# Local attention and two expert layers: sums, exponentials and normalising one place later, turning three places behind, q and k loaded ahead of v

**Trace summary.** One profiled execution on the slowest core, in us unless ns is written; L12 is line 12 of the kernel. 1 busy time (PEld: TensorE's weight loads), 2 busy tenths in 40 slices (PEclk: granted clock), 3 DMA queues, 4 the chain that ended last, 5 costly groups with the idle time before them and its releaser, 6 DMA issues.

```text
span 812.5 us, 15472 instructions
## 1 busy us (share of the span) xinstructions
PE 745.4 (92%) x4867; PEld 613.7 (76%) x4868; DVE 492.9 (61%) x937; ACT 333.3 (41%) x430; POOL 195.6 (24%) x241
## 2 busy tenths in 40 slices
PE   2698889888999999999999988999999999999993
PEld 1477778678788887888877867678888888888883
DVE  4776776627966988879897876821426423455210
ACT  1244444434534644446452532022636535556221
POOL 4557373411011111111211100101112112221211
PEclk9998777967999999999999998989999999999997
DMA  9964312281861644537464430431345642561110
GB/s 260 267 181 113 106 59 80 91 326 43 320 262 41 213 174 142 179 118 228 161 238 152 150 130 13 162 99 53 140 141 173 209 142 72 207 209 73 39 39 17
DMA packets 46583, 118.26 MB, mean 146 GB/s; under 512 B 5943, under 2 KB 5943, under 8 KB 45840
## 3 DMA queue, kind: packets, MB, share of 16 engines
q1 hardware_dynamic: 35552, 88.32, 33.2%
q0 software_dynamic: 7200, 22.55, 8.0%
q10 hardware_dynamic: 3792, 6.87, 2.2%
HBM read 100.68 MB, written 18.09 MB: 146 GB/s over the span
## 4 chain that ended last, share of the span: by engine, by line
PE 61%; DVE 19%; issue 9%; ACT 3%; POOL 3%; DVEq 2%; DMA 1%; SPq 0%; POOLq 0%; ACTq 0%
PE psum L1150 15%; PE psum L1122 14%; PE psum L1128 8%; PE psum L1155 7%; PE psum L1137 3%; DVE w_lo L731 3%; DVE psum L889 2%; PE psum L1108 2%; PE psum L1053 2%; POOL prob L380 2%; PE psum L1046 2%; PE psum L1028 1%; DMA qT<-in_q_cols 1%; DVE l_now L889 1%; PE psum L1170 1%
## 5 line engine op out<-in xcount | busy, mean ns | idle before, releaser
L731 DVE TENSOR_TENSOR w_lo<-staged,w_hi 128x1024 f32 (+1 forms) x128 | 148.1, 1220 | 25.7 <-issue 23.0
L1150 PE MATMUL psum<-w_hi,hid_hi 128*128 128x512 f32 x352 | 141.7, 402 | 4.5 <-ACT hid_hi L592 2.9
L1122 PE MATMUL psum<-w_hi,x_hi 128*128 128x512 f32 x352 | 143.1, 407 | 1.6 <-ACT x_hi L571 1.6
L1122 PE MATMUL psum<-w_lo,x_hi 128*128 128x512 f32 x352 | 140.6, 399 | 0.0
L878 DVE TENSOR_TENSOR hid_lo<-psum,hid_hi 128x1024 fp32r<-128x1024 f32 x44 | 53.8, 1223 | 141.1 <-ACT hid_hi L592 141.1
L1150 PE MATMUL psum<-w_lo,hid_hi 128*128 128x512 f32 x352 | 137.9, 392 | 0.0
L542 ACT ACTIVATE w_hi<-staged 128x1024 f32 (+1 forms) x128 | 124.7, 1048 | 4.1 <-issue 3.7
L565 ACT ACTIVATE y_sb<-psum,gate_list 128x512 f32<-128x512 f32 x44 | 30.3, 689 | 203.6 <-PE psum L1155 200.6
L889 DVE CUSTOM_DVE_ANT_0 psum<-y_sb,wg 128x512 f32<-128x512 f32 x168 | 109.9, 728 | 0.0
L1128 PE MATMUL psum<-w_hi,x_lo 128*128 128x512 f32 x352 | 90.0, 398 | 3.4 <-DVE x_lo L872 3.4
L1155 PE MATMUL psum<-w_hi,hid_lo 128*128 128x512 f32 x352 | 87.1, 389 | 0.0
(11 more groups left out here) (170 smaller groups left out, 945.1 us busy)
## 6 DMA issues: line engine op xcount, KB each, us to landing
staged<-in_moe_w SPq DMA_DIRECT2D x128, 512.0 KB, 5.4
y_rows<-y_sb POOLq DMA_DIRECT2D x22, 256.0 KB, 4.7
v_win<-in_v_rows SPq DMA_DIRECT2D x36, 140.0 KB
staged<-in_v_rows SPq DMA_DIRECT2D x8, 576.0 KB
x_rows<-x_out ACTq DMA_DIRECT2D x18, 256.0 KB, 2.7
kT<-in_k_cols SPq DMA_DIRECT2D x3, 1164.0 KB, 13.8
qT<-in_q_cols SPq DMA_DIRECT2D x3, 1152.0 KB, 16.5
wg<-in_w_gate_t ACTq DMA_DIRECT2D x1, 2048.0 KB, 10.5
```

Of the source, the lines that this page charges most:

```text
L731: w.tensor_tensor(w_lo[:, at], staged[:, c * PIECE:(c + 1) * PIECE], w_hi[:, at].bitcast(F32), ALU.subtract).then_inc(lo_done[half], 1)
L1122: m.matmul(psum[:, c, :], x_hi[:, i, :], wt[:, o:o + 512], start=(i == 0 and wt is w_hi), stop=False)
L1150: m.matmul(psum[:, 5, :], hid_hi[:, i, :], wt[:, o:o + DM], start=(i == 0 and wt is w_hi), stop=False)
```

**Old kernel.**

| | before |
|---|---|
| median of 3 runs | 808.87 us (806.44 to 815.70) |
| profiled execution, its span | 814.17 us, 812.5 us |
| busy in the span: TensorE, VectorE, ACT, POOL | 745.4, 492.9, 333.3, 195.6 us |
| first step of the routing on VectorE (L751) starts | 185.50 us |
| loads in the first slice of 20 us | 260 GB/s |
| VectorE waits for ACT's exponential of a local unit, 40 to 185 us | 31.3 us, 17 times |

**Task.**

```python
def sm_attn(qq, kk, vv):
    s = scale * np.matmul(qq, kk.transpose(0, 1, 3, 2))
    s = s - np.max(s, axis=-1, keepdims=True)
    a = np.exp(s)
    a = a / (np.sum(a, axis=-1, keepdims=True) + 1e-09)
    return np.matmul(a, vv)
# q, k, v: (4, 8, 576, 64) f32; q_d, k_d, v_d: means over 4 rows
out_up = np.repeat(sm_attn(q_d, k_d, v_d), 4, axis=2)
mask = np.abs(pos[:, None] - pos[None, :]) < 4
out_local = sm_attn(q, k, v)      # with scores outside mask set to -1e9
x = (out_up + out_local) as (2304, 512)
for each of two layers:           # 8 experts, 512 -> 1024 -> 512
    e_idx = argmax(x @ w_gate)
    x = gate_w * (relu(x @ w1[e_idx]) @ w2[e_idx])   # layer 1 has an output gate too
```

**Patch.** The ring of score buffers grows from three to four (prob, dprob and their maxima and sums). In place k, VectorE takes the maxima of unit k and then the sums of unit k-1; ACT takes the exponentials of k-1, ahead of its copies out of PSUM; POOL shifts unit k and normalises k-1. The turning moves from k-2 to k-3, and what follows it moves by one as well. All q and k of batch 0 are loaded ahead of its v. The v of batch 0 is summed by VectorE in place 2 and no longer by POOL; the constant tables are made ahead of the first unit and no longer in place 2. In the diff, which is cut, the renaming of `% 3` to `% RING` in further lines, the new semaphore `counted` and the waits that it replaces are left out.

```diff
+RING, TURN = 4, 3
-        self.slots = range(self.n + 5)
+        self.slots = range(self.n + TURN + 3)
-        for b, slots in enumerate(((0, 1, 2), (4, 5, 6), (11, 12, 13), (19, 20, 21))):
+        for b, slots in ((1, (4, 5, 6)), (2, (11, 12, 13)), (3, (19, 20, 21))):
-        prob = [sb_early(f"prob{i}", [P, H, KS + 1]) for i in range(3)]
+        prob = [sb_early(f"prob{i}", [P, H, KS + 1]) for i in range(RING)]
...
 # SyncE
             load_qk(0, slice(1, 2), qk_first[1])
-            load_v4(0)
             load_qk(0, slice(2, 3), qk_first[2])
             load_qk(0, slice(3, 4), qk_first[3])
+            load_v4(0)
...
             for slot in order.slots:
+                if slot == 2:
+                    load_v4(1)
+                    load_qk(2, slice(0, HP), qk_in[2])
 # POOL
+            g.iota(iota_i[:, :], [[1, P]], base=0, channel_multiplier=0).then_inc(counted, 1)
+            g.iota(from_row_i[:, :], [[0, 1]], base=0, channel_multiplier=1).then_inc(counted, 1)
...
             for k in order.slots:
                 if order.unit(k, "local"):
                     shift(k)
+                if order.unit(k - 1):
+                    normalise(k - 1)
                 if k in order.v_steps:
                     sum_v(*order.v_steps[k])
-                if order.unit(k):
-                    normalise(k)
 # ACT
             for k in order.slots:
-                if order.unit(k - 5, "local"):
-                    logits_out(order.units[k - 5][1])
-                if order.unit(k - 2):
-                    probs_out(k - 2)
-                if order.unit(k - 4, "local"):
-                    rows_out(order.units[k - 4][1])
-                if order.unit(k - 3, "pooled"):
-                    pooled_out(k - 3)
-                if order.unit(k):
-                    exps(k)
+                if order.unit(k - TURN - 3, "local"):
+                    logits_out(order.units[k - TURN - 3][1])
+                if order.unit(k - 1):
+                    exps(k - 1)
+                if order.unit(k - TURN):
+                    probs_out(k - TURN)
+                if order.unit(k - TURN - 2, "local"):
+                    rows_out(order.units[k - TURN - 2][1])
+                if order.unit(k - TURN - 1, "pooled"):
+                    pooled_out(k - TURN - 1)
 # VectorE
+            def sum_first_v():
+                total = v_sum[:, 0, :, :]
+                dve.wait_ge(v4_in, 32)
+                chain.link(w.tensor_tensor(total, v4[:, :, 0, :], v4[:, :, 1, :], ALU.add))
+                chain.link(w.tensor_tensor(total, total, v4[:, :, 2, :], ALU.add))
+                w.tensor_tensor(total, total, v4[:, :, 3, :], ALU.add).then_inc(v_pooled, 1)
...
-                if k >= 3:
-                    dve.wait_ge(bank_full, k - 2)
+                if k >= RING:
+                    dve.wait_ge(bank_full, k - RING + 1)
...
-            dve.wait_ge(consts, 6)
+            dve.wait_ge(consts, 2 * RING)
+            tables()
             pool_pair(0, 0)
             pool_pair(0, 1)
             for k in order.slots:
-                if k == 2:
-                    tables()
                 if order.unit(k):
                     maxima(k)
-                if order.unit(k - 3, "local"):
-                    add_pooled(k - 3)
-                if order.unit(k):
-                    sums(k)
+                if order.unit(k - 1):
+                    sums(k - 1)
+                if order.unit(k - TURN - 1, "local"):
+                    add_pooled(k - TURN - 1)
                 if order.unit(k + 2, "pooled"):
                     pool_pair(*order.units[k + 2][1:])
+                if k == 2:
+                    sum_first_v()
 # TensorE
             for k in order.slots:
                 if order.unit(k):
                     scores(k)
-                if order.unit(k - 5, "local"):
-                    gate_logits(order.units[k - 5][1])
-                if order.unit(k - 2):
-                    turn_probs(k - 2)
-                if order.unit(k - 4, "local"):
-                    rows(order.units[k - 4][1], k - 4)
-                if order.unit(k - 3):
-                    times_v(k - 3)
+                if order.unit(k - TURN - 3, "local"):
+                    gate_logits(order.units[k - TURN - 3][1])
+                if order.unit(k - TURN):
+                    turn_probs(k - TURN)
+                if order.unit(k - TURN - 2, "local"):
+                    rows(order.units[k - TURN - 2][1], k - TURN - 2)
+                if order.unit(k - TURN - 1):
+                    times_v(k - TURN - 1)
```

More of the change, by code:

```diff
@@ L160, in attention_moe @@
         dprobT = [buf[:, 0:4 * SD].rearrange("p (s c n) -> p s c n", s=2, c=2) for buf in turned]
-        dprob = [sb_early(f"dprob{i}", [HALF, 2, 2, SD + 1]) for i in range(3)]
+        dprob = [sb_early(f"dprob{i}", [HALF, 2, 2, SD + 1]) for i in range(RING)]
         d_out = sb_early("d_out", [P, HP, N // FACTOR])
         xT = [sb_early(f"xT{i}", [P, HP, P]) for i in range(3)]
[L164 to L167, removed]
+        row_max = sb_early("row_max", [P, RING, H])
+        row_sum = sb_early("row_sum", [P, RING, H])
+        dmax = sb_early("dmax", [HALF, RING, 2, 2])
+        dsum = sb_early("dsum", [HALF, RING, 2, 2])
         mask_hi = sb_early("mask_hi", [P, KS])
@@ L209, in attention_moe @@
          s_exp, s_inv, s_norm, bank_full, bank_read, pv, out_read, x_ev, x_tr, x_copy,
-         l_mm, l_copy, cleared, ident_done, band_done) = [sem(n) for n in (
+         l_mm, l_copy, cleared, counted, ident_done, band_done) = [sem(n) for n in (
              "consts tok_table wg_in v4_in pooled v_part v_pooled scored s_read shifted_in "
              "s_exp s_inv s_norm bank_full bank_read pv out_read x_ev x_tr x_copy "
-             "l_mm l_copy cleared ident_done band_done").split()]
+             "l_mm l_copy cleared counted ident_done band_done").split()]
         (shifted, exp_done, z_ready, z_done, hot_ready, ranked, meta_ready, pairs_ready, row_ready, pairs_listed,
@@ L372, in _ @@
             last.then_inc(tok_table, 1)
-            g.iota(iota_i[:, :], [[1, P]], base=0, channel_multiplier=0).then_inc(tok_table, 1)
-            g.iota(from_row_i[:, :], [[0, 1]], base=0, channel_multiplier=1).then_inc(tok_table, 1)
             def shift(k):
                 pool.wait_ge(s_read, k + 1)
-                g.tensor_tensor(prob[k % 3][:, :, 0:KS], prob[k % 3][:, :, 0:KS],
-                                row_max[:, k % 3, :].unsqueeze(2).to_broadcast([P, H, KS]),
+                g.tensor_tensor(prob[k % RING][:, :, 0:KS], prob[k % RING][:, :, 0:KS],
+                                row_max[:, k % RING, :].unsqueeze(2).to_broadcast([P, H, KS]),
                                 ALU.subtract).then_inc(shifted_in, 1)
@@ L386, in normalise @@
                 if order.unit(k, "local"):
-                    g.tensor_tensor(prob[k % 3][:, :, 0:KS], prob[k % 3][:, :, 0:KS],
-                                    row_sum[:, k % 3, :].unsqueeze(2).to_broadcast([P, H, KS]),
+                    g.tensor_tensor(prob[k % RING][:, :, 0:KS], prob[k % RING][:, :, 0:KS],
+                                    row_sum[:, k % RING, :].unsqueeze(2).to_broadcast([P, H, KS]),
                                     ALU.mult).then_inc(s_norm, 1)
                 else:
-                    g.tensor_tensor(dprob[k % 3][:, :, :, 0:SD], dprob[k % 3][:, :, :, 0:SD],
-                                    dsum[:, k % 3, :, :].unsqueeze(3).to_broadcast([HALF, 2, 2, SD]),
+                    g.tensor_tensor(dprob[k % RING][:, :, :, 0:SD], dprob[k % RING][:, :, :, 0:SD],
+                                    dsum[:, k % RING, :, :].unsqueeze(3).to_broadcast([HALF, 2, 2, SD]),
                                     ALU.mult).then_inc(s_norm, 1)
@@ L403, in sum_v @@
                 else:
-                    pool.wait_ge(v_part, b * (FACTOR - 2) + f - 1)
+                    pool.wait_ge(v_part, (b - 1) * (FACTOR - 2) + f - 1)
                     g.tensor_tensor(total, total, part, ALU.add).then_inc(v_part if f < FACTOR - 1 else v_pooled, 1)
@@ L517, in exps @@
                     act.wait_ge(shifted_in, k + 1 - order.n_pooled[k])
-                    a.activation(prob[k % 3][:, :, 0:KS], prob[k % 3][:, :, 0:KS], ACT.Exp,
+                    a.activation(prob[k % RING][:, :, 0:KS], prob[k % RING][:, :, 0:KS], ACT.Exp,
                                  scale=SCALE).then_inc(s_exp, 1)
                 else:
-                    a.activation(dprob[k % 3][:, :, :, 0:SD], dprob[k % 3][:, :, :, 0:SD], ACT.Exp,
+                    a.activation(dprob[k % RING][:, :, :, 0:SD], dprob[k % RING][:, :, :, 0:SD], ACT.Exp,
                                  scale=SCALE / FACTOR ** 2).then_inc(s_exp, 1)
             for k in order.slots:
-                if order.unit(k - 5, "local"):
-                    logits_out(order.units[k - 5][1])
-                if order.unit(k - 2):
-                    probs_out(k - 2)
```

(35 more changed lines are left out.)

**Predicted.** The prediction took VectorE to set attention's pace, with TensorE's half clock limiting the gain. 9 us from the pairs plus 6 at the start minus 2 in the drain made 13 us off 808.9: 796 us, range 784 to 807.

**Effect.** Run time went down by 3.4%.

The changed kernel takes 781.28 us (median of 4 runs, 779.73 to 783.84), the kernel before 807.65 us in the same comparison (806.25 to 815.70): a ratio of 0.966, 95% interval 0.959 to 0.973. It is 26 us faster, outside the range that was given (784 to 807). The profiled execution of before, at 814.17 us, was one of its slower ones, so differences between the two traces come out some 4 us larger than between the medians.

A forecast was written before the change was run, and what follows sets the result against it.

The forecast's parts named there:

- VectorE is the pace of the pairs: Attention's local units: VectorE sets the pace, sums of paired units 8.83 us apart, with 2.00 us waiting in each local unit.
- With the same mixture of clocks TensorE takes back at least half: Attention's twelve pairs: TensorE, partly at half clock, takes back at least half of the 31 us wait, leaving 8 to 10 us.
- The price of a pair on TensorE: Attention pairs: one pair costs TensorE about 6.8 us at full clock, over 11 us at half clock.
- VectorE's floor of 7.3 us a pair: Attention pairs: with TensorE at full clock, VectorE's 7.3 us a pair would be the floor.
- 6 us at the start: Start of attention: earlier q and k, moved tables and four exponential waits gone, against three added sums of v, gain 6 us.
- A drain 2 us longer for turning one place later: End of attention: turning one place later adds one more place to the drain, costing about 2 us.
- The way to the slower side: TensorE, starved in short gaps, spends 30 us more at half clock, giving 811 us; slower by over 1% had chance 0.06.

**Why the prediction was wrong.**

The direction and the main mechanism were right; what was forecast to stand against it was not. 796 us with a range of 784 to 807 was forecast, and 781.28 us came. The main cause of the gain is that VectorE no longer stands still for a local unit's exponential. Before, it waited 2.00 us in nearly every local unit and paired units stood 8.83 us apart. After, it has the sums of the unit ahead to do, and undisturbed pairs stand 6.5 us apart. From local unit 0 to local unit 13 its idle time fell from 33.2 to 15.2 us, which is about 18 of the 19.2 us by which this stretch became shorter. With the late sums, exponentials and normalising put back into the unit's own place, and all else of the change left in, the kernel took 813.62 us, 0.8% more than before.

**VectorE is the pace of the pairs: right.** In the kernel before, with matmuls of no use added that held TensorE's granted clock at 1.00 from 40 to 140 us, the sums stayed 8.83 us apart and the time was unchanged (808.54 against 809.68 us).

**"With the same mixture of clocks TensorE takes back at least half": this is the step that failed.** It gave the twelve pairs 8 to 10 us. From local unit 0 to 13 they gained 19.2 us (112.7 to 93.6), and 21.7 us in a kernel that had the new places but the old start. TensorE took back next to nothing: VectorE's waits for it in this stretch were 3.6 us before and 3.9 us after. Two things were wrong in the step.

- The mixture of clocks was taken as given, when it followed from the gaps that VectorE's waits left to TensorE. With these filled, TensorE was busy 94.7 of the 100 us from 40 to 140 (89.1 before), but with the mean clock at 0.95 instead of 0.81, and it got through more units in them. With the late sums undone and all else of the change kept, the mean clock was 0.81 again. The Trainium skill, TensorE: Matmul & The Clock Gate, in What's actually happening, has the throttled state as the default from which activity releases the array. The traces agree: with the sums of batch 1's v moved two places later TensorE idled 4.40 us once and went on at half speed, and where its idle time was filled with useless matmuls the clock stayed at 1.00.
- The price of a pair on TensorE, put at 6.8 us at the full clock, was too high; no run shows that figure. With the new places and the old start TensorE was busy about 5.8 us a pair (an estimate from 17.5 us in three pairs) at a granted clock of 1.00, less than VectorE's 6.5.

Half clock cost the kernel before little in its pairs: three of them took 10.03 to 10.13 us and not 8.83, 3.7 us in all.

**VectorE's floor of 7.3 us a pair: too high.** 8.83 us less the waits of 2.00 and 0.15 us leaves 6.7, and 6.53 was measured. Over twelve pairs the difference between 7.3 and 6.7 is some 7 us, an estimate, that the forecast gave away before it counted TensorE at all.

**What did hold VectorE back is a term that the forecast did not have: POOL's sums of v.** They stand in POOL's program order ahead of the next subtraction. Of the 13 us that VectorE still waited in this stretch, 8.1 are three waits for exponentials behind these sums: 5.69 us for batch 1, where POOL stood on the load, then 1.16 and 1.24 us for batches 2 and 3.

**6 us at the start: nearly right at its place, hardly there at the end.** Local unit 0 began 5.1 us sooner. The wait of 3.82 us for the third pair of heads and the four waits of 0.75 us went, as forecast, but a new wait of 3.04 us for batch 1's q came. The new start alone measured 811.20 against 809.68 us, nothing. With the new places and the old start the kernel took 786.11 us, with both 781.28, in different comparisons whose intervals overlap (ratios 0.966 to 0.980 and 0.959 to 0.973). In the traces of these two the lead of 3.1 us at local unit 0 is 0.6 us at local unit 13, lost in waits for TensorE, partly at half clock. So the start's share of the gain is between nothing and some 5 us and stays open.

**A drain 2 us longer for turning one place later: not seen.** With late sums, the way from local unit 13 to the routing took 34.0 us turning three places behind and 34.2 turning two. Against the kernel before, where it took 39.4 us, 5.4 us are missing, but that is not shown to come from the change: with the sums in their own place it took 34.7 us with the new start alone and 40.0 with the late turning added, at mean granted clocks of 0.85 and 0.76 (0.75 in the kernel before). All these are single profiled executions.

**Turning three behind.** The forecast counted only its cost. With late sums and the turning left at two places behind, the kernel took 795.04 us against 812.91, as TensorE then waits for POOL's normalising. The third place is worth a third to two fifths of the gain; with the sums in their own place it gains nothing (813.62 us).

**The way to the slower side**, short gaps that keep TensorE at half clock for 30 us more, did not come about; the gaps became fewer.

**What to carry to other kernels.**

When an engine stands still in every round for a chain over two others, give it the next round's work first, and then move the consumer back by as many places as the chain became longer: late sums with the old consumer gave some three fifths to two thirds here, the later consumer the rest, and the later consumer without late sums nothing. Size such a change by the row-to-row floor of the engine that sets the pace (its period less its own waits), and do not take over a second engine's clock from the old trace if its low clock lies behind the very gaps that the change fills. Then look for what else stands in program order ahead of the short chain: here the sums of v on POOL made the longest wait that was left. A lead won at the start has to be followed to the end: here 3.1 us were 0.6 us thirteen local units later.

**What had not been expected of the hardware.**

Holding TensorE's granted clock at 1.00 with useless matmuls, from 0.81, gave no time at all (ratio 1.000, 0.996 to 1.004), so half clock can be free where another engine sets the pace.

The constant tables' first cast, 128x128 int32 to f32 on VectorE, took 0.99 us ahead of the first unit and 2.23 us in place 2, where a sum of v ran on POOL beside it; with the new places and the old start, again beside such a sum, it took 2.35 us. Of the three sums of v on VectorE the second took 2.05 us where its neighbours took 1.19 and 1.22. The timelines of the changed kernel, VectorE's and POOL's:

```profile
18.32 2.05 DVE L675 TENSOR_TENSOR v_sum<-v_sum,staged 72x1024 f32<-72x1024 f32 x1
```

```profile
17.25 2.04 POOL L394 TENSOR_TENSOR dprob<-dprob,dsum 72x576 f32<-72x576 f32 x1 [2.47 <-DVE dsum L704]
```

POOL's normalising began beside the first sum and ended beside the second, and it too took longer than its neighbours' 1.14 or 1.15 us. In the kernel with batch 1's sums moved two places later the v of batch 0 landed later, VectorE's first sum began at 18.75 us, and the same normalising ran without a sum beside it:

```profile
18.75 1.22 DVE L674 TENSOR_TENSOR v_sum<-staged 72x1024 f32<-72x1024 f32 x1 [1.58 <-DMA staged<-in_v_rows]
20.01 1.22 DVE L675 TENSOR_TENSOR v_sum<-v_sum,staged 72x1024 f32<-72x1024 f32 x1
```

```profile
17.25 1.14 POOL L394 TENSOR_TENSOR dprob<-dprob,dsum 72x576 f32<-72x576 f32 x1 [2.47 <-DVE dsum L704]
```

Both long operations are gone there. So the two engines held each other up where these operations overlapped, by 0.8 to 0.9 us each; no run was made for this question alone.
